# Fewer of the first layer's weight parts loaded during attention, and ScalarE's waits for them part by part

**Profiler page.** One profiled execution on the slowest core, in us unless ns is written; L12 is line 12 of the kernel. 1 busy time (PEld: TensorE's weight loads), 2 busy tenths in 40 slices (PEclk: granted clock), 3 DMA queues, 4 the chain that ended last, 5 costly groups with the idle time before them and its releaser, 6 DMA issues.

```text
span 481.3 us, 8578 instructions
## 1 busy us (share of the span) xinstructions
PE 462.0 (96%) x3250; PEld 377.3 (78%) x3250; DVE 325.5 (68%) x790; ACT 293.2 (61%) x624; POOL 86.4 (18%) x95
## 2 busy tenths in 40 slices
PE   6889888899999999999999999999999999999997
PEld 4668677678888887888888888888888888888875
DVE  6668777344568865776655856997669595958471
ACT  4859887425776554776756677765265556454541
POOL 4625565002433000000000200043203030000000
PEclk9959999989999999999999999999999999999999
DMA  6575986440000200111011033431000101010011
GB/s 210 165 248 160 335 277 190 155 177 0 0 1 0 58 29 23 30 36 45 25 42 44 22 132 114 139 96 48 0 0 1 44 1 44 1 44 23 22 44 44
DMA packets 20218, 36.94 MB, mean 77 GB/s; under 512 B 4944, under 2 KB 9296, under 8 KB 20048
## 3 DMA queue, kind: packets, MB, share of 16 engines
q1 hardware_dynamic: 20176, 36.39, 23.5%
HBM read 33.23 MB, written 3.15 MB: 76 GB/s over the span
## 4 chain that ended last, share of the span: by engine, by line
PE 78%; SPq 8%; DMA 6%; DVE 4%; ACT 1%; issue 1%; ACTq 0%
PE ps L1588 27%; PE ps L1638 15%; PE ps L1664 13%; PE ps L1612 10%; PE ps L1570 8%; DMA k_sb<-in_k_t 3%; DMA w_out_raw<-in_w_out 2%; PE ps L1647 2%; SPq L449 2%; SPq L448 1%; PE ps L1447 1%; DMA w_in_raw<-in_w_in 1%; SPq L441 1%; PE ps L1512 1%; SPq L446 1%
## 5 line engine op out<-in xcount | busy, mean ns | idle before, releaser
L1588 PE MATMUL ps<-act_hi,w_out_hi 128*128 128x512 f32 x192 | 74.7, 389 | 0.0
L1588 PE MATMUL ps<-act_hi,w_out_lo 128*128 128x512 f32 x192 | 74.7, 389 | 0.0
L1588 PE MATMUL ps<-act_lo,w_out_hi 128*128 128x512 f32 x192 | 74.7, 389 | 0.0
L642 ACT ACTIVATE probs<-probs,neg_max 128x208 f32<-128x208 f32 (+2 forms) x96 | 43.2, 454 | 7.7 <-DVE neg_max L1001 7.7
L580 POOL TENSOR_TENSOR probs<-probs,row_inv 128x416 f32<-128x416 f32 (+2 forms) x48 | 40.5, 865 | 36.5 <-DVE row_inv L1014 36.5
L1447 PE MATMUL ps<-k_sb,q_sb 64*64 64x128 f32 (+4 forms) x640 | 33.4, 316 | 10.4 <-DMA k_sb<-in_k_t 5.7
L1588 PEld LDWEIGHTS ps<-act_lo,w_out_hi 128*128 128x128 f32 x192 | 36.0, 188 | 7.5
L1588 PEld LDWEIGHTS ps<-act_hi,w_out_lo 128*128 128x128 f32 x192 | 36.0, 188 | 7.5
L1588 PEld LDWEIGHTS ps<-act_hi,w_out_hi 128*128 128x128 f32 x192 | 36.1, 188 | 7.4
L790 ACT ACTIVATE e_snaps_home<-e_snaps_home 128x512 f32<-128x512 f32 x32 | 20.1, 628 | 35.4 <-DVE e_snaps_home L1232 35.4
L1664 PE MATMUL ps<-w_out_hi,ln_hi 128*128 128x512 f32 x96 | 38.3, 399 | 0.1
(11 more groups left out here) (190 smaller groups left out, 1156.4 us busy)
## 6 DMA issues: line engine op xcount, KB each, us to landing
w_out_ring<-in_w_out SPq DMA_DIRECT2D x32, 256.0 KB, 2.6
w_in_raw<-in_w_in SPq DMA_DIRECT2D x12, 512.0 KB, 3.8
w_out_raw<-in_w_out SPq DMA_DIRECT2D x8, 512.0 KB, 5.7
v_sb<-in_v SPq DMA_DIRECT2D x16, 192.0 KB, 4.1
out<-out_sb SPq DMA_DIRECT2D x12, 256.0 KB, 2.0
k_sb<-in_k_t SPq DMA_DIRECT2D x7, 408.0 KB, 7.1
q_sb<-in_q_t SPq DMA_DIRECT2D x7, 384.0 KB, 5.1
v_mix<-in_v SPq DMA_DIRECT2D x32, 64.0 KB, 2.7
```

The costliest lines, as they stand in the source:

```text
L642: last = nc.scalar.activation(probs[:, b, u, cols], probs[:, b, u, cols], ACT.Exp, scale=-1.0, bias=neg_max[:, b, u, i:i + 1], accum_out=r ...
L1588: last = mm(ps[:, Y_BANK[t] + c, :], w[slot][:, c * P:(c + 1) * P], a[slot], start=(first and m == 0), stop=(final and m == 2), skip_group ...
```

**Starting point.**

| what | us |
|---|---|
| median of 3 runs | 479.18 |
| lowest and highest of them | 478.81, 480.22 |
| the profiled execution's own time | 483.13 |
| its span | 481.3 |
| TensorE matmul busy | 462.0 (96%) |
| VectorE busy | 325.5 (68%) |
| ScalarE busy | 293.2 (61%) |
| GpSimd busy | 86.4 (18%) |
| share of the chain that ended last: TensorE | 78% |
| share of it: SyncE's issues | 8% |
| share of it: DMA | 6% |

**Computes.**

```python
# attention, q, k, v: (2, 8, 768, 64)
scores = scale * np.matmul(q, k.transpose(0, 1, 3, 2))
scores = np.where(is_sink | in_window, scores, -1000000000.0)
a = np.exp(scores - np.max(scores, axis=-1, keepdims=True))
a = a / (np.sum(a, axis=-1, keepdims=True) + 1e-09)
x = heads_to_columns(np.matmul(a, v))          # (1536, 512)
# first layer, w_in: (512, 2048), w_out: (2048, 512)
h = np.maximum(x @ w_in, 0.0)
x = h * h @ w_out
# second layer, w_in: (512, 1024), w_out: (1024, 512)
h = x @ w_in2
solu = h * softmax(h)
ln = (solu - mean(solu)) / np.sqrt(var(solu) + 1e-06) * g_ln
out = ln @ w_out2
```

**Change tried.**

`load_w1(1)` no longer stands behind the third pair's q and k. Part 1 is issued behind the values of pair 3, part 2 behind those of pair 5, parts 3 and 4 behind attention's last loads, and parts 5 to 8 once attention is done, behind the load of the second layer's w_out. ScalarE and VectorE split the first two chunks of w_in in pair 5 and no longer in pair 0. ScalarE no longer waits for all 8 parts before its first chunk: it waits at each chunk for the part that the chunk reads.

```diff
+W1_AT = {3: 1, 5: 2}
+W1_EARLY = 4
...
             def banded_loads():
                 sp.wait_ge(scores_done, NP)
                 load_qk(2)
-                load_w1(1)
                 for p in range(2, PAIRS):
                     if p < LAST:
                         sp.wait_ge(scores_done, NP * p)
                         load_qk(p + 1)
                     sp.wait_ge(pv_done, 2 * (p - 1))
                     load_v(p)
-                    load_w1(p)
-                load_w1(W1_PARTS)
+                    if p in W1_AT:
+                        load_w1(W1_AT[p])
+                for part in range(len(W1_AT) + 1, W1_EARLY + 1):
+                    load_w1(part)
...
             sp.wait_ge(x_ready, 1)
             sp.dma_start(w2_out_raw[:, :, :], w2_out).then_inc(w2_out_sem, 16)
+            for part in range(W1_EARLY + 1, W1_PARTS + 1):
+                load_w1(part)
...
         # ScalarE, attention
-                    if p == 0:
-                        w_in_first(1)
-                act.wait_ge(w1_in_sem, 16 * W1_PARTS)
-                act.wait_ge(w1_out_sem, 16 * W1_PARTS)
+                    if p == 5:
+                        w_in_first()
                 chunk(0, 0, 0, 2)
...
             def w_in_high(n, j):
+                act.wait_ge(w1_in_sem, 16 * (j // W1_PART + 1))
                 nc.scalar.activation(w1_in_hi[:, n % 2, :, :], ...)
...
             def chunk(t, j, u, ahead):
                 ...
+                act.wait_ge(w1_out_sem, 16 * (j // W1_PART + 1))
                 nc.scalar.activation(w1_out_hi[:, u, :], src, ACT.Copy).then_inc(w1_out_hi_done, 1)
...
         # VectorE, attention
-                    if p == 0:
+                    if p == 5:
                         w_in_first()
```

More of the change, by code:

```diff
@@ L494, in general_loads @@
                     load_v(p)
-                    load_w1(p)
-                load_w1(W1_PARTS)
+                    if p <= W1_EARLY:
+                        load_w1(p)
             sp.wait_ge(path_ready, 1)
@@ L683, in general_attention, with w_in_first @@
                                          accum_out=gen_sum[:, :]).then_inc(gen_exp_done, 1)
-                w_in_first(W1_PARTS)
+                w_in_first()
             def w_in_high(n, j):
+                act.wait_ge(w1_in_sem, 16 * (j // W1_PART + 1))
                 nc.scalar.activation(w1_in_hi[:, n % 2, :, :], w1_in_raw[:, j, :, :] if isinstance(j, int) else w1_in_raw[:, bass.ds(j, 1), :, :].rearrange("p a c f -> p (a c) f"), ACT.Copy).then_inc(w1_in_hi_done, 1)
-            def w_in_first(parts):
-                act.wait_ge(w1_in_sem, 16 * parts)
+            def w_in_first():
                 w_in_high(0, 0)
```

**Forecast.** Until about 93 us the kernel was taken to be paced by loads as much as by TensorE. Terms of 3 + 4 + 3 = 10 us off 479.2 gave a forecast of 469.5 us, range 463.5 to 475.

**Effect.** Faster: a run takes 1.4% less time than it did.

The changed kernel takes 471.86 us, the median of four runs from 471.60 to 474.69, against 479.21 us before (478.81 to 480.22): 7.35 us less, a ratio of 0.9857 with a 95% interval of 0.9816 to 0.9898. Beside fresh runs of the kernel before on another chip it was 473.29 against 482.38 us, 9.1 us less and a ratio of 0.9818 (0.9756 to 0.9879).

What follows compares the result with a forecast made beforehand.

Steps and rivals of the forecast that it cites:

- That loads pace the start and the gain reaches the end whole: Until about 93 us: loads pace the kernel as much as TensorE; behind attention TensorE has no gaps.
- The stop in pair 0: Pair 0: ScalarE and VectorE no longer stop for a weight part that takes 6.25 us to land; 3 us.
- k in time: Attention's pairs: without a megabyte of weights per pair, k lands before it is wanted; 4 of 5.7 us.
- The first chunk no longer waits for all parts: First chunk: it no longer waits for all eight parts, and ScalarE's 3.7 us wait goes; counted as 3 us.
- That the late parts and the new waits would not show: First tile: the last four parts, about 5.7 us each, and ScalarE's small waits per chunk should not show.
- The way to a slower kernel: First tile: late parts or computed waits stall 16 chunks by 0.8 us each, about 482 us; slower had 0.03.
- The clock, priced only in pair 0: Behind pair 0's stop: TensorE idled 2 us and ran at clock 0.51 for 8 us of work; together 3 us.

Runs made afterwards that it cites:

- ScalarE's waits alone: The kernel before, changed only so that ScalarE waits for each weight part by itself; loads and split as before: 477.90 us, ratio 0.9896.

**Why the prediction was right, with three of its terms off.**

The prediction was 469.5 us, 9.7 us below 479.2, with a range of 463.5 to 475 (its sum, 10 us off 479.2, would be 469.2). Measured were 471.86 us, 7.35 less than before, and 473.29 us on another chip, 9.1 less. The main cause is that TensorE waits for 6 us less before and at the end of attention: 9.3 us in place of 15.4 up to the first product by w_out. The rest is clock: its matmuls up to there took 80.1 us in place of 85.5 in the profiled executions, because it runs fewer stretches at half clock. All that comes later took 380.4 us in both.

That the total came so near is in part luck. The prediction counted 9 us of idle time (2 for a stop early in attention, 4 for k, 3 for the first chunk) where 6.1 came, and 1 us of clock where the profiled executions had 5.4 and the medians leave 1 to 3.

**That loads pace the start and the gain reaches the end whole.** Right. In eight profiled executions, of six kernels with the loads, the split and the waits in different places, the span behind the first product by w_out was 380.3 to 380.4 us.

**The stop in pair 0, where ScalarE and VectorE waited for the first weight part to split it, taken as 3 us: 2 us of idle time and one for the half clock.** TensorE's gap there was 2.0 us in one profile of the kernel before and 2.9 in another. It is gone with the split in pair 5, also with all loads where they were (475.79 us). The half clock was read wrongly: in the profile that was read, it began near 24.4 us, before the stop's gap, which ended at 28.8, and behind a gap of 1.82 us for k. What the step also missed is that the split was moved and not removed. ScalarE's two copies and 1.29 us of VectorE's subtractions now stand in front of pair 5's masks; with the wait for k beside them TensorE lost about 1.9 us there in each of three profiles.

**k in time, taken as 4 of 5.7 us.** Mis-sized: the waits went to 2.5 us, so 3.2 us came, and 1.1 us went into small new gaps. Of the 3.2, 0.9 lies near 22 us, at a k issued ahead of all weights, where the gap varies from profile to profile by as much; the waits behind it went from 3.9 to 1.6 us. The reason given for holding back, that ScalarE would be the next bound, was wrong: from 25 to 35 us TensorE is now busy for 10.00 of 10 us and ScalarE for 9.22. What was left of k's wait behind 22 us stood behind one more load of a full part. With the second weight part moved behind attention too, it went, but the masks' wait grew to 1.95 us and the time stayed at 472.67 us beside 473.29.

That the place of the weight loads costs TensorE's time is shown: with all of them back, and the rest as changed, idle time was 12.0 in place of 9.3 us, and an execution at full clock took 474.12 in place of 471.60 us. The mechanism that the prediction names, a megabyte of weights ahead of k, is only a part of it. k landed 7.1 us after its issue before and 5.8 after (medians of seven loads; 6.0 and 5.5 in the second profiles, 6.8 with all loads back). The Trainium skill ("DMA: Bandwidth & Descriptors", "Queues, rings and completion order") says that each DMA engine takes a queue's descriptors in order, which agrees. But with SyncE's extra issues back at an eighth of their bytes, k landed after 5.6 us and the kernel still took 474.10 us at full clock, 475.34 in the median: k was issued 1.0 to 2.9 us later than in the changed kernel. The moment of issue, which the prediction left out, counts too, and how the two share stays open.

**The first chunk no longer waits for all parts, taken as 3 us.** Nearly right: TensorE's gap there was 2.4 us. ScalarE's own wait of 3.7 us, from which the 3 was taken, is the wrong row to read; TensorE still had the second chunk's product to do during part of it. With these waits, part by part, as the only change the gap went, and the kernel took 477.90 against 482.39 us.

**That the late parts and the new waits would not show.** Right. Parts 5 to 8 were issued from 87 to 108 us, TensorE had no gap from there to 115 us, and behind that the kernel took as long as before. The way to a slower kernel that the prediction named, 0.8 us lost in each of 16 chunks, did not happen.

**The clock, priced only in pair 0.** This is the step that failed most. It was read as one stretch of one execution. In fact the kernel before falls to the half clock in several places, in some executions more than in others: its runs went from 478.8 to 485.8 us, and in 14 of them the mean granted clock was 0.977 to 0.996, against 0.989 to 1.000 in eight runs of the changed kernel. The gaps alone are 6 us in either pair of profiles; the medians differ by 7.35 us where the kernel before had 479.21 and by 9.1 where it had 482.38, and the clock is the one other thing that the ledger shows to differ. Each stretch at half clock within attention began at, or up to 2.5 us behind, a gap of 1.5 us or more, but not each such gap had one: with the second weight part behind attention too, the kernel had a gap of 1.95 us and kept its full clock in the execution profiled. That a gap causes the fall was not tested by filling one, so why the changed kernel meets fewer of them is argued and not shown.

The full ledger between the two first profiles, in idle time: 2.4 us at the end of attention, 2.0 in pair 0, 2.3 for k behind that (3.9 to 1.6), 0.5 in all the gaps up to 23 us, less 1.1 of new small gaps, which makes the 6.1 us between 15.4 and 9.3; and 5.4 us of clock, which with them makes the 11.5 us between the two spans.

**What to carry to other kernels.**

- Before sizing what a late load costs, add up the bound engine's own gaps, not those of the engine that waits for the load: 3.7 us of ScalarE's wait were 2.4 us of TensorE's.
- Where work is moved out of a stalled place, look for what it delays in the new one; here the split and the wait for its weights cost 2 to 3 us in pair 0, and the split about 1.9 in pair 5, partly hidden behind a load. Removing that load's wait then gave nothing.
- Loads that nobody needs soon do not belong in a queue ahead of loads that are needed next: they delay both the issue of those and their landing. Part-by-part waits are what allows moving them.
- Split the gain into idle time and clock by comparing the busy time of the same matmuls, and compare executions at full clock with each other; a half clock in a profile can hide a load that comes late.

**What the runs showed of the hardware.**

The spread between runs of one kernel comes in good part from the clock. The second profile of the changed kernel took 1.8 us more than the first, with idle time of 9.6 against 9.3 us and busy time of 81.6 against 80.1; in stretches of 2 us it shows half clock early on, and again behind a gap of 1.50 us:

```profile
8.00:10.00 2.00, 1.30 (x28) 0.52 0.85 278
...
70.00:72.00 2.00, 2.00 (x19) 0.50 0.28 69
```

In the first profile neither stretch is below full clock. Stretches wholly at one level show 0.50 (1.2 GHz) or 1.00 (2.4 GHz). The Trainium skill ("TensorE: Matmul & The Clock Gate", Part 1: The HAM clock gate) says that the activity monitor behind the clock runs freely and does not reset when a kernel starts, so that one kernel's slow matmuls at its start differ in number from run to run. The profiles do not settle whether that is the cause here: behind a gap of 1.7 us near 6 us, which all eight executions have, the clock fell in two, and in both a gap of 0.40 or 0.57 us for k followed that the others lack.

A mean granted clock does not tell what it cost. ScalarE's waits alone had a mean of 0.986 over the span and lost 2.7 us (82.8 − 80.1) of TensorE time; the kernel before had the same 0.986 and lost 5.4 us. The difference is where the half clock fell. In the changed kernel's second profile TensorE was at half clock from about 8 to 14.5 us, and yet the matmul behind the gap near 48 us started at 48.56 us, against 48.34 in the profile at full clock: that stretch cost 0.2 us. TensorE had to wait for the k near 22 us in both, and its products began there at 22.04 and 21.97 us.
